# Feed-forward buffers moved to multiples of 512 bytes in a fused delta-rule attention and two-layer feed-forward kernel

## The diff under test

Per partition, `norm` is 384 bytes, `consts` 64, `beta_blk` 128; the four weight tensors are 24,576 bytes each, `x_hi`, `x_lo` and `x_res` 6,144 each, `tmp`, `g_hi` and `g_lo` 2,048 each, and `stage1` 24,576. `norm` is opened first, ahead of the weights; `consts` and `beta_blk` are opened last among the attention's buffers. Layer 2's buffers over the attention's take 65,536 bytes and the attention's more, so `consts`, at their end, is not overwritten. No instruction, shape or wait differs.

```diff
+    norm = sb("norm", [P, 3, 2 * U])
     wi_hi, wi_lo = (sb(n, [P, FT, KT, P], F32R) for n in ("wi_hi", "wi_lo"))
     wo_hi, wo_lo = (sb(n, [P, FT, DM], F32R) for n in ("wo_hi", "wo_lo"))
     with ExitStack() as shared:
         x_res = [sb("x_res0", [P, KT, NT], where=shared)]
     x_hi, x_lo = [sb("x_hi0", [P, KT, NT], F32R)], [sb("x_lo0", [P, KT, NT], F32R)]
     tmp = [sb(f"tmp{i}", [P, NT]) for i in range(2)]
-    consts = sb("consts", [P, 16])
     with ExitStack() as early:
         stage1 = sb("stage1", [P, RING * WCH * DM], where=early)
...
         beta_key = sb("beta_key", [P, STEPS, U], where=att)
-        beta_blk = sb("beta_blk", [P, BLK], where=att)
-        norm = sb("norm", [P, 3, 2 * U], where=att)
         kn = sb("kn", [P, 4, U, Q2], where=att)
...
         state = sb("state", [P, 2, PAIRS, D], where=att)
+        beta_blk = sb("beta_blk", [P, BLK], where=att)
+        consts = sb("consts", [P, 16], where=att)
```

## What the kernel has to compute

```python
# attention; q, k, v: (4, 8, 768, 48), beta: (4, 8, 768)
k_n = k / (norm(k, axis=-1) + 1e-6)
for t in range(768):
    y[:, :, t] = einsum('bhd,bhde->bhe', q[:, :, t], state)
    v_old = einsum('bhde,bhd->bhe', state, k_n[:, :, t])
    state += beta_t * einsum('bhd,bhe->bhde', k_n[:, :, t], v_t - v_old)
x = y.transpose(0, 2, 1, 3).reshape(3072, 384)
# layer 1: w_in (384, 2048), w_out (2048, 384)
h = x @ w_in;  g = maximum(h, 0) + log1p(exp(-abs(h)));  x = g @ w_out
# layer 2: its own w_in and w_out of the same shapes
h = x @ w_in;  g = h * cos(h);  out = g @ w_out
```

## The kernel as it stood

| | before |
|---|---|
| time, median of 3 runs | 1088.73 us (1088.68 to 1089.83) |
| time of the profiled execution | 1093.39 us |
| its span | 1091.5 us |
| mean granted TensorE clock | 0.982 of full speed |
| TensorE matmul busy | 998.4 us, 91% |
| TensorE weight load busy | 854.3 us, 78% |
| VectorE busy | 763.7 us, 70% |
| ScalarE busy | 493.7 us, 45% |
| GpSimd busy | 326.3 us, 30% |
| DMA queue q1 | 40.91 MB, 15.6% of 16 engines' span |
| chain that ended last | PE 81%, DVE 10%, POOL 4% |

### One profiled run, no edit

The page is one execution under the profiler, slowest core; times in us unless marked ns, Lnnn a source line. Parts: engine busy times, 40 slices in busy tenths (PEclk is TensorE's granted clock), DMA queues, the critical chain, the costliest instruction groups (busy, mean ns, idle before and its releaser), DMA issues.

```text
span 1091.5 us, 25200 instructions
## 1 busy us (share of the span) xinstructions
PE 998.4 (91%) x11000; PEld 854.3 (78%) x11000; DVE 763.7 (70%) x1105; ACT 493.7 (45%) x785; POOL 326.3 (30%) x376
## 2 busy tenths in 40 slices
PE   5035779999999999999999999999999999999997
PEld 5035668877887888788788888899999999999996
DVE  3997375868767686876654588777777777677765
ACT  4112245355445635444554544544445445454443
POOL 2253770492097049209600157110100001010000
PEclk9998698999999999999999999999999999999999
DMA  8212300220031021001100621102002020010101
GB/s 179 86 43 47 60 16 17 39 51 16 18 60 45 17 40 51 16 17 32 45 17 2 200 62 59 58 1 58 1 1 59 1 58 1 1 29 1 29 1 30
DMA packets 100702, 42.62 MB, mean 39 GB/s; under 512 B 76496, under 2 KB 95952, under 8 KB 100592
## 3 DMA queue, kind: packets, MB, share of 16 engines
q1 hardware_dynamic: 100544, 40.91, 15.6%
q10 hardware_dynamic: 48, 0.10, 0.0%
HBM read 31.56 MB, written 9.44 MB: 38 GB/s over the span
## 4 chain that ended last, share of the span: by engine, by line
PE 81%; DVE 10%; POOL 4%; issue 1%; SPq 1%; ACT 1%; DMA 0%; DVEq 0%
PE bank L1194 12%; PE bank L1195 11%; PE bank L1196 11%; PE bank L1214 6%; PE bank L1216 6%; PE bank L1215 6%; PE bank L1218 6%; PE bank L1220 5%; PE bank L1219 5%; POOL inv L382 2%; POOL blk L379 2%; PE bank L924 2%; PE bank L964 1%; PE bank L1044 1%; DVE blk L740 1%; DVE inv L743 1%
## 5 line engine op out<-in xcount | busy, mean ns | idle before, releaser
L1194 PE MATMUL bank<-x_hi,wi_hi 128*128 128x512 f32 x576 | 233.5, 405 | 1.4 <-DVE x_lo L704 1.4
L1195 PE MATMUL bank<-x_lo,wi_hi 128*128 128x512 f32 x576 | 227.9, 396 | 0.0
L1196 PE MATMUL bank<-x_hi,wi_lo 128*128 128x512 f32 x576 | 227.6, 395 | 0.0
L884 DVE TENSOR_TENSOR g_lo<-tmp,g_hi 128x512 fp32r<-128x512 f32 x192 | 158.6, 826 | 6.6
L584 ACT ACTIVATE tmp<-bank,consts 128x512 f32<-128x512 f32 x96 | 66.0, 688 | 178.8 <-PE bank L1196 178.8
L593 ACT ACTIVATE tmp<-bank 128x512 f32<-128x512 f32 x96 | 57.4, 598 | 185.6 <-PE bank L1196 182.9
L875 DVE SCALAR_TENSOR_TENSOR tmp<-bank,tmp 128x512 f32<-128x512 f32 x96 | 66.0, 688 | 102.0 <-ACT tmp L597 101.9
L1214 PE MATMUL bank<-wo_hi,g_hi 128*128 128x384 f32 x384 | 129.8, 338 | 1.8 <-DVE g_lo L884 1.8
L1216 PE MATMUL bank<-wo_hi,g_lo 128*128 128x384 f32 x384 | 129.7, 338 | 0.0
L1215 PE MATMUL bank<-wo_lo,g_hi 128*128 128x384 f32 x384 | 129.6, 337 | 0.0
L1196 PEld LDWEIGHTS bank<-x_hi,wi_lo 128*128 128x128 f32 x576 | 109.2, 189 | 24.9
(11 more groups left out here) (103 smaller groups left out, 1554.2 us busy)
## 6 DMA issues: line engine op xcount, KB each, us to landing
stage<-in_moe_w_in SPq DMA_DIRECT2D x32, 192.0 KB, 3.6
stage<-in_moe_w_out SPq DMA_DIRECT2D x8, 768.0 KB, 5.2
kn<-in_k SPq DMA_DIRECT2D x48, 96.0 KB, 3.1
res_v<-in_v SPq DMA_DIRECT2D x24, 192.0 KB, 3.7
qn<-in_q SPq DMA_DIRECT2D x24, 192.0 KB, 3.9
x_t<-x_res SPq DMA_DIRECT2D x6, 768.0 KB, 3.8
x_raw<-x_t SPq DMA_DIRECT2D x6, 768.0 KB, 5.7
out_x<-res SPq DMA_DIRECT2D x24, 192.0 KB, 3.2
```

Source lines behind the costliest of these rows:

```text
L884: nc.vector.tensor_tensor(lo, g, hi.bitcast(FP32), ALU.subtract).then_inc(g_ready, 1)
L1194: mm(dst, wi_hi[:, ft, kt, :], hi[:, kt, :], start=(kt == 0), stop=False)
L1195: mm(dst, wi_hi[:, ft, kt, :], lo[:, kt, :], start=False, stop=False)
L1196: last = mm(dst, wi_lo[:, ft, kt, :], hi[:, kt, :], start=False, stop=(kt == KT - 1))
```

## On the chip

Change in run time: -0.37%.

| | before | after |
|---|---|---|
| time, median | 1088.75 us (1084.45 to 1091.77, 11 runs) | 1084.61 us (1082.64 to 1086.18, 11 runs) |
| ratio to before | | 0.9963, 95% interval 0.9949 to 0.9977 |
| time of the profiled execution | 1093.39 us | 1085.27 us |
| its span | 1091.5 us | 1083.4 us |
| mean granted TensorE clock | 0.982 | 0.984 |

The kernel is 4.1 us faster, with an interval of about 2.5 to 5.6 us. The two profiled executions differ by 8.1 us, so they exaggerate, and part of what they show is not in the median. The engines' program order is the same in both.

A forecast was written before the change was run, and what follows sets the result against it. The prediction took TensorE to bound the kernel and summed 1088.7 us before, minus 0.3 us for the key load at the start, minus 0 for addresses, to 1088.4 us, with a range of 1084 to 1091 us.

The forecast's parts named there:

- the likeliest case: Whole kernel: time within 0.2% of before, given a chance of 0.58.
- TensorE bounds the stretch: Layer 2: TensorE is busy for all of both 150 us stretches, one matmul starting every 199 ns.
- Addresses don't matter to TensorE: Feed-forward: an engine's SBUF read costs the same at any address, as weight loads took 190 and 188 ns; 0 us.
- The key load at the start: Kernel start: the last key load, 3.40 us, gains 0.3 us at most from pieces at a multiple of 256.
- Slower, by 7.5 us: Feed-forward: accesses at one phase meet in SBUF, each of 3,744 matmuls 2 ns longer, 1096 us; slower by over 0.2%: 0.16.
- The chances: Whole kernel: faster by over 0.2% 0.26, within 0.2% 0.58, slower by over 0.2% 0.16.
- A weight load that shortens: TensorE's weight loads, 188 ns: shorter at phase zero, up to a few per cent gain; faster by over 0.2%: 0.26.

## Looking back

### Why the range held and the likeliest case did not

The main cause of the measured 4.1 us (ratio 0.9963, interval 0.9949 to 0.9977) is that TensorE's work runs slightly closer together once all feed-forward buffers stand at the same distance past a multiple of 512 bytes. Ten of the twelve tiles, from the first to the last copy out of each layer's accumulators, take 3.4 us less in the two profiles (778.1 against 774.7 us), 2.5 of them in layer 1, and 2.5 to 3.4 us less in any pair of kernels with the two layouts. It is the agreement between buffers and not the multiple of 512 that counts: with `consts` alone moved to the end, so that all of the feed-forward stood at 128, the kernel took 1083.67 us and the ten tiles 774.8 us; with all of it at 64, 1084.42 and 774.9 us. So small a shift reaches the end because TensorE has next to no idle time there: it was busy for 300 of 300 us in two stretches of layer 2, and for 430 of 435 us in layer 1.

- **TensorE bounds the stretch.** Right: in both kernels it is busy for all of each 150 us stretch of layer 2.
- **Addresses don't matter to TensorE, a term of 0.** This is the step that failed. The prediction reasoned that a weight load took 190 ns out of a tensor at 128 and 188 ns out of one at 192, so the phase was without effect. The instruction's duration was the wrong thing to look at: matmuls and loads overlap, and 336 matmuls of a tile need only be 1 ns further apart to make it 0.34 us longer. And both phases were in the same kernel, so comparing them could not show what their difference costs. The trace of before held a sign of it: layer 2's tiles were 67.3 and 66.9 us in turn, as x stood in the second or the first buffer, 64 bytes or 0 off the weights' phase. That pattern is the smaller part, as layer 2 gained 0.9 us in five tiles. Layer 1's five tiles gained 2.5 us, 0.2 to 0.8 us each, with x in either buffer. There `g` is the 512-column moving operand, 64 bytes off the weights in every tile, while in layer 2 it is the one that is loaded as weights; whether that makes the difference was not tested. The term was 2.5 to 3.4 us, not 0.
- **The key load at the start, 0.3 us at most.** Not seen as such: it took 3.40 us before and 3.49 after. The start of the squares behind it lay between 17.2 and 18.5 us in nine profiles, with no clear order by address.
- **The start as a whole was not in the sum.** In the profiles it gives 6.1 us. VectorE's steps on `norm` are held up while GpSimd splits weight pieces. With the addresses of before, GpSimd's first subtraction of that stretch took 3.52 us and the first of the steps 3.1 us; with the new ones 3.44 and 1.6 us, and the keys were ready 4.6 us earlier, 3.8 of them by these steps. This pairing held in all profiles with that GpSimd work running beside: two with the old distance between `stage1` and the weights, five with none. That the 0.08 us decide it is not shown. But the timed gain is smaller. Both profiled executions of the kernel before took 1093.4 us, 5 to 6 us over its medians of 1087.5 to 1088.8, while the others' lay within 1.6 us of theirs, and no timed run of it took longer than 1092.7 us. A kernel with weights, `stage1` and `g` at one phase, and x in the first buffer 128 bytes off it, gained 7.5 us in its profiled execution, 5.6 of them ahead of tile 0's end, and 1.5 us in its median, inside its interval. So by subtraction, an estimate, most of the timed 4.1 us is the tiles' 3, and about 1 us is left for the start. The one timed comparison of the two layouts with the meeting of VectorE and GpSimd taken out of both gave 1.5 us (1082.68 against 1081.17), which with 12 and 8 runs can't be told from 0 or from 3. How often the long form of the meeting comes up in an execution that isn't profiled stays open.
- **Slower, by 7.5 us, if all buffers at one phase collide.** It did not come: equal phases turned out the better ones.
- **The chances.** Within 0.2% had 0.58 and faster by more had 0.26; the time fell at -0.37%, inside the range of 1084 to 1091 us by 0.6 us. A weight load that shortens was named as the possible gain; the load stayed at 189 ns, so the gain was foreseen in direction by one clause and not in its mechanism. That the range held is in part luck: the sum behind it had neither the tiles' 3 us nor the start.

The Trainium skill, "SBUF — State Buffer", section "SBUF: two separate sides", says that a GpSimd instruction and a VectorE instruction that runs in a two-port mode, or has two SBUF inputs while GpSimd's reads SBUF, take one shared pair of ports as an exclusive lock: whichever starts first has it for the whole instruction, and the other fully blocks. The trace agrees as far as it goes, though it doesn't show the steps' modes: steps on 32 columns that take 0.18 to 0.49 us at their shortest took 1.0 to 3.3 us here and ended within 0.1 us of a GpSimd instruction's end in both kernels. The wait that keeps GpSimd away brought the scaling of the keys from 4.57 to 1.76 us, and the kernel with the old addresses from 1087.49 to 1082.68 us, more than the whole change did.

### What to carry to other kernels

When one engine is busy without a gap for hundreds of microseconds, compare the lengths of like stretches (tiles, blocks) that differ only in which of two buffers they use: a pattern of long and short in turn names an effect that mean durations hide. Keep small tensors out from between the large ones, so that all large operands share one phase; moving 64 bytes was worth 0.5% here (1083.67 against 1088.34 us). And when a change without any new instruction moves the profile by 8 us, look for two engines that hold each other up at a shared resource, and believe the timed runs before the profile.

### What the runs showed that was not expected

- Operands 64 bytes apart in phase cost TensorE 0.4%: ten tiles took 777.6 to 778.1 us in three profiles with that layout and 774.7 to 775.1 us in five with equal phases, at phases 0, 64 and 128 alike. With x of every other tile (and two `tmp` buffers) 128 bytes off, they took 776.2 us, with the loss in layer 1; layer 2's tiles were equal in length again. Before, the shorter of layer 2's two tiles, with weights and x at 128 and `g` at 192, was at 66.92 us even a little shorter than the 66.99 us at equal phases. So not every distance costs, and why this is so, the traces don't show.
- GpSimd's first subtraction of 1,536 columns after 65 us took 3.52 to 3.53 us in the three profiles with its two inputs 64 bytes apart in phase and 3.44 to 3.45 us in the six at equal phases. The later one of the same shape lay closer together, 3.44 to 3.48 against 3.42 to 3.45 us.
- VectorE's steps, some 0.2 to 0.5 us of work each, lost up to 3.1 us each behind GpSimd's instructions. Whether the scaling at their end started just ahead of GpSimd's last subtraction or just behind it made 2 us of difference in its length (2.57 against 4.58 us).
- A wait of GpSimd on VectorE made both kernels faster: 1082.68 us against 1087.49 with the old addresses, 1081.17 us (against 1084.61 in an earlier comparison) with the new ones.
